# Later second maximum, scale and high halves in the preparation of the next layer's weights

**Profile.** One profiled execution on the slowest core, in us unless ns is written; L12 is line 12 of the kernel. 1 busy time (PEld: TensorE's weight loads), 2 busy tenths in 40 slices (PEclk: granted clock), 3 DMA queues, 4 the chain that ended last, 5 costly groups with the idle time before them and its releaser, 6 DMA issues.

```text
span 1318.4 us, 38885 instructions
## 1 busy us (share of the span) xinstructions
PE 1178.9 (89%) x13470; PEld 1065.1 (81%) x13470; DVE 855.1 (65%) x2335; ACT 614.5 (47%) x1083; POOL 438.7 (33%) x478
## 2 busy tenths in 40 slices
PE   3577764789989999999999999899999999999997
PEld 2567664577877888889999989788999998999996
DVE  3888878658888999998777777643434343333332
ACT  1866666235445555554445545233333333333332
POOL 1177767443423333332222222322222222222222
PEclk9776665689989999999999999999999999999999
DMA  8677873849999689767434536349424645423451
GB/s 245 182 230 258 249 240 104 240 111 225 242 252 250 150 245 293 182 184 201 110 101 107 139 71 161 74 129 236 120 58 111 167 109 166 112 55 105 109 140 54
DMA packets 236048, 214.78 MB, mean 163 GB/s; under 512 B 176895, under 2 KB 209307, under 8 KB 229954
## 3 DMA queue, kind: packets, MB, share of 16 engines
q1 hardware_dynamic: 209408, 148.85, 43.5%
q0 software_dynamic: 25520, 64.49, 16.7%
q10 hardware_dynamic: 1042, 0.47, 0.1%
HBM read 114.22 MB, written 69.62 MB: 139 GB/s over the span
## 4 chain that ended last, share of the span: by engine, by line
PE 60%; DVE 16%; issue 8%; DMA 6%; SPq 3%; another core or an unknown queue 2%; ACT 2%; POOL 2%; DVEq 0%; POOLq 0%; ACTq 0%
PE bank L862 59%; DVE am L1126 2%; DMA wslot<-image 2%; DVE hl L1362 2%; DVE split L1201 2%; DMA stage<-in_moe_w 2%; POOL rows L607 1%; DVE wam L1090 1%; DVE wslot L1228 1%; PE bank L867 1%; DVE split L1204 1%; DMA xT<-rows 1%; DMA image<-split 1%; ACT rowt L719 1%
## 5 line engine op out<-in xcount | busy, mean ns | idle before, releaser
L1362 DVE SCALAR_TENSOR_TENSOR hl<-bank,hh 128x512 f16<-128x512 f32 x480 | 330.6, 689 | 358.6 <-ACT hh L803 323.1
L803 ACT ACTIVATE hh<-bank 128x512 f16<-128x512 f32 x480 | 286.0, 596 | 477.9 <-PE bank L862 394.7
L862 PE MATMUL bank<-xT,wslot 128*128 128x256 f16 (+1 forms) x3920 | 469.2, 275 | 12.3 <-DVE hl L1362 6.8
L862 PE MATMUL bank<-wslot,hh 128*128 128x192 f16 x3136 | 424.6, 248 | 7.9 <-DMA wslot<-image 3.2
L862 PE MATMUL bank<-wslot,hl 128*128 128x192 f16 x1568 | 387.9, 247 | 0.4 <-issue 0.4
L862 PEld LDWEIGHTS bank<-xT,wslot 128*128 128x128 f16 (+1 forms) x3920 | 329.6, 98 | 71.1 <-issue 23.3
L862 PEld LDWEIGHTS bank<-wslot,hh 128*128 128x128 f16 x3136 | 280.6, 98 | 29.0 <-issue 17.9
L691 POOL DMA_INDIRECT out_tokens<-y,idxt x120 | 116.9, 974 | 368.1 <-ACT y L815 314.1
L632 POOL DMA_INDIRECT rows<-rowt,idxp x120 | 127.2, 1060 | 327.5 <-PE bank L862 191.1
L862 PEld LDWEIGHTS bank<-wslot,hl 128*128 128x128 f16 x1568 | 154.3, 98 | 1.1 <-issue 0.9
L607 POOL DMA_INDIRECT rows<-rowab,idxa x96 | 107.8, 1123 | 78.5 <-issue 47.8
(11 more groups left out here) (175 smaller groups left out, 1275.9 us busy)
## 6 DMA issues: line engine op xcount, KB each, us to landing
wslot<-image SPq DMA_DIRECT2D x21, 1024.0 KB, 5.5
split<-image SPq DMA_DIRECT2D x16, 1024.0 KB
wslot<-image SPq DMA_DIRECT2D x21, 768.0 KB
split<-image SPq DMA_DIRECT2D x16, 768.0 KB
image<-split POOLq DMA_DIRECT2D x18, 512.0 KB
image<-split SPq DMA_DIRECT2D x8, 1024.0 KB
image<-split POOLq DMA_DIRECT2D x9, 768.0 KB
stage<-in_moe_w SPq DMA_DIRECT2D x8, 768.0 KB
```

Of the source, the lines that this page charges most:

```text
L803: nc.scalar.activation(hh[:, c, :], bank[c][:, :], ACT.Relu).then_inc(hh_out, 1)
L862: return nc.tensor.matmul(o, a, b_, start=start, stop=stop, skip_group_check=True)
L1362: V.scalar_tensor_tensor(hl[:, c, :], bank[c][:, :], 0.0, hh[:, c, :], ALU.max, ALU.subtract).then_inc(hl_out, 1)
```

**Starting point.**

| | before |
|---|---|
| median of 3 runs | 1319.23 us |
| the profiled execution | 1319.9 us |
| its span | 1318.4 us |
| TensorE matmul busy | 1178.9 us (89%) |
| VectorE (DVE) busy | 855.1 us (65%) |
| ScalarE (ACT) busy | 614.5 us (47%) |
| GpSimd (POOL) busy | 438.7 us (33%) |
| mean granted TensorE clock | 0.929 of full speed |

**Computes.**

```python
# layer 1 (x is the result of the seven-tap sum, N=14336, D=192, E=8, F=1024)
expert_idx = np.argmax(x @ w_gate, axis=1)
for e in range(E):
    xe = x[expert_idx == e]
    h = np.maximum(xe @ w1[e], 0.0)
    out[expert_idx == e] = gate_w[mask, None] * (h @ w2[e])
# layer 2: the same with its own w_gate, w1, w2, and a factor
# 1 / (1 + exp(-(x @ w_output_gate))) of the chosen expert
```

**Patch.** On VectorE the maximum of part two (`w2`) is taken in the third tile of a group instead of at the end of the second. GpSimd's reduction over the partitions follows it, after the third piece of the image is sent. The scale is computed in the fourth tile after the first low half, instead of in the third. On ScalarE the high half of part one moves from the end of the third tile to the fourth, after ReLU 0, and that of part two moves from after ReLU 0 to after ReLU 1. The low halves on VectorE stay where they were.

```diff
@@ gpsimd
-                weight_maxima(i + (E - 1), 0)
                 scatter_row(i * 2 - 2, 0, 3)
                 paced(i * (4 * NP) + 10)
                 next_image(i, 2)
+                weight_maxima(i + (E - 1), 0)
                 scatter_pair(i * 2 - 1, 1)
@@ scalar, tile
                 relu_hi(t, 0)
                 if prep and v == 1 and s == 1:
+                    weights_hi(i + (E - 1), 0, next_stored[0], i * 32, 0)
+                relu_hi(t, 1)
+                if prep and v == 1 and s == 1:
                     weights_hi(i + (E - 1), 0, next_stored[1], i * 16, 1)
-                relu_hi(t, 1)
...
                 relu_hi(t, 3)
-                if prep and v == 1 and s == 0:
-                    weights_hi(i + (E - 1), 0, next_stored[0], i * 32, 0)
@@ vector, tile
-                    if prep and v == 1:
-                        weights_scale(i + (E - 1), 1, i - 1, 0)
+                if prep and v == 1 and s == 1:
+                    weights_scale(i + (E - 1), 1, i - 1, 0)
                 if splitting:
                     scale_out(k - 1)
                 hidden_lo(t, 1)
...
                 if prep and s == 1:
                     weights_part(i, v, 0)
+                if prep and s == 0 and v == 1:
+                    weights_part(i, 0, 1)
...
-                if prep and s == 1:
-                    weights_part(i, v, 1)
+                if prep and s == 1 and v == 1:
+                    weights_part(i, 1, 1)
```

**Outcome.** The kernel now needs 2.1% more time.

The changed kernel takes 1348.51 us (median; 1343.54 to 1354.84) against 1320.98 us for the kernel before in the same series: a ratio of 1.0211, 95% interval 1.0179 to 1.0244. It is slower by about 28 us. All of it arises while weights are prepared. In the first group the row transposes of the second tile start at 304.48 us in the profiled execution after and at 304.76 us before; from the start of the last low half of part two (the last instruction of the preparation) to the end, the profiled executions take 723.3 us after (1348.3 - 625.05) and 723.4 us before (1318.4 - 595.04).

What follows compares the result with a forecast made beforehand. VectorE was taken to set the pace in the eight preparing groups. Added waits of 2.4 us per group, 19 us over eight, partly offset by gains, made 15 us net: 1334 us, range 1316 to 1346.

Steps and rivals of the forecast that it cites:

- the chain that was named: Fourth tile: ReLU 1 waits for subtraction 0, scale and 2.00 us high half; 1.58 us half precedes row copy; 19 us.
- VectorE's waits: Fourth tile: VectorE idles 1.3 us before subtraction 1 and 1.7 us more for the row copy, together 3.0 us.
- The count of 2.4 us more per group: VectorE's idle time per preparing group: 3.0 us after the change against 0.63 us before; 19 us over eight groups.
- The engine that sets the pace: In the eight groups of four tiles preparing a second-layer expert, VectorE sets the pace, 7 to 9 tenths busy.
- 15 us net: Whole kernel: 19 us of added waits over eight groups, partly offset by gains, counted as 15 us slower.
- two gains: The 1.41 us wait for the image store on ScalarE goes, and the third tile sheds 0.7 us.
- The way to the other side: Late third tile stalls TensorE; relief of 0.7 us, store up to 1 us per group: 1306 us; over 1% faster 0.12.

**Why the prediction named the right chain and too small a cost.**

The forecast was 1334 us, 1316 to 1346, more likely slower. The kernel became slower by 28 us, to 1348.51 us, through the chain that was named, but at a price that the forecast did not have.

**The main cause.** In the fourth tile of each group of four that prepares a second-layer expert, the scale and both high halves stand in one row ahead of ReLU 1 and of ScalarE's copy of the routed rows (the row copy). The rows' low halves therefore come late, and TensorE waits 3.63 us (0.99 us before) for them ahead of its row transposes; after this wait its granted clock falls to 0.50, and it is 0.6 over the 4 us behind the wait. A group grew from 36.6 to 41.0 us. With both high halves moved behind the row copy, and maximum, reduction and scale left late, the kernel was 1.0048 of the one before instead of 1.0211. With the high halves late and everything else early it was 1.0072. With only the maximum and the reduction put back it stayed at 1.0197.

**VectorE's waits were sized well.** It was to wait 1.3 us ahead of subtraction 1 (the tile's second low half) and 1.7 us for the row copy; it waited 1.34 and 1.50 us. The count of 2.4 us more per group is close to the 2.6 us by which TensorE's wait grew (3.63 - 0.99) and to the 2.9 us by which its idle time grew.

**The engine that sets the pace was named wrong.** The forecast said VectorE. In the last groups before the change TensorE was busy 35.4 of 36.6 us, VectorE 33.9. The added waits of VectorE cost time because TensorE, which had little to spare, stood at the end of the chain.

**The step that failed is the end of the sum, "15 us net".** It counted 19 us for the chain over eight groups, took 4 us off for two gains, and added nothing for the clock. First, the price of a TensorE wait was taken as its length. Afterwards the same matmuls took 36.9 us in a group instead of 35.4, because the clock was low behind the wait. With TensorE kept busy in that wait by matmuls of no use the clock stayed at 1.00, and a group took 39.66 us instead of 41.02; over the whole kernel that run, at 1.0175, is not clearly apart from 1.0211. Second, the two gains did not count. They were a wait of 1.41 us for the image store on ScalarE and 0.7 us in the third tile, together 17 us over eight groups, and the forecast does not say how they become 4 us. The store's wait was read in one group. In the kernel before, the second high half waits for a store in two of the eight groups, 5.0 us in all, and after the change the longer wait for the scale (2.59 us) covers that stretch. The third tile had no less to do on VectorE: it lost the 0.7 us of the scale and took on the second maximum of 1.75 us. In the late groups TensorE's idle time grew by 2.9 us, where 15 us net are 1.9 us per group, and the clock took 1.5 us more.

**The rest of the sum.** 4.4 us in eight groups would be 35 us. In the two profiled executions the groups differ. By the end of the first group the kernel after was 7.0 us behind (336.11 against 329.14); a wait of 3.16 us for weights from memory there is not in the trace of before, and no run shows whether it belongs to the change. The second and third groups added only 0.9 us, the last five 22.1 us. The second group was already slow in the kernel before: there the second high half waited 3.58 us for the store of the image, and TensorE's transposes waited 4.59 us:

```profile
361.68 1.57 ACT L741 ACTIVATE split<-stage,winv 128x1536 f16<-128x1536 f32 x1 [3.58 <-DMA image<-split]
```

```profile
365.74 0.82 PE L867 MATMUL bank<-ident,rowt 128*128 128x128 f16 x6 [4.59 <-DVE rowt L1135]
```

That group and the one behind it, in which TensorE also waited 2.56 us for weights from memory, took 40.6 and 42.2 us at clocks of 0.93 and 0.95; after the change the same two took 40.7 and 43.0 us. The clock behind the wait of 4.59 us, in the kernel before by windows of 2 us:

```profile
366.00:368.00 2.00, 2.00 (x14) 1.56 (x12) 1.99 (x2) 0.81 (x1) 0.00 (x0) 0.50 1.22 127
368.00:370.00 2.00, 2.00 (x15) 1.84 (x13) 2.00 (x5) 0.60 (x1) 0.00 (x0) 0.50 1.10 356
370.00:372.00 2.00, 2.00 (x24) 1.66 (x21) 1.54 (x1) 0.81 (x1) 0.00 (x0) 0.81 0.72 254
```

The price of the clock (the column PEclk) could thus have been read from the trace of before.

**The way to the other side** was that the relieved third tile and the store's wait would win, at 1306 us. No run became faster than the kernel before. A gain at the store shows in one group: with the high halves behind the row copy the second group took 38.1 us instead of 40.6 us, and the second high half no longer waited for the store. The late groups of that kernel took 38.4 us against 36.6, part of that from a new wait of 1.58 us for the copy of the transposed rows, and at the end it was 1.0048 of the one before.

**What to carry to other kernels.**

When a late input is pushed later, follow every instruction that stands behind its consumer on the in-order engine; the ones that matter are those that another engine waits for, here a row copy of 0.83 us. Work with slack belongs behind such a link, even if its own input is ready: the high halves in front of the row copy cost 0.7% also with the scale early. A wait of an engine that is otherwise full costs its length and, on TensorE, can cost what the clock loses behind it (here 1.5 us behind 3.63 us). Find out first which engine is full in the stretch itself. Look in the trace of before for a place where the same wait already happened and read both prices there.

**What the runs showed of the hardware.**

Waits of the same length did not always cost the clock. With the row copy moved ahead, TensorE waited 2.17 us in each of three groups in a row; behind the first the granted clock was 0.60 over 4 us, behind the second it stayed at 1.00, behind the third it was 0.50 over 2 us. The two kinds of group differed by 1.0 us. With the scale early, waits of 1.94 and 2.15 us kept 1.00 in the last groups, while one of 2.24 us was followed by 0.66 over 5 us. In the changed kernel one of 2.02 us was followed by 0.61 over 4 us. After the waits of 3.46, 3.63 and 4.59 us that were looked at the clock fell. What decides between 2.0 and 2.3 us was not tried.
